# Layer 1's second products one step later, TensorE's order in the beginning rewritten, and the low parts of four late steps on GpSimd

## The edit

`LAG1` goes from 2 to 3: in layer 1 `down` of a step is issued one `up` later, and on ScalarE and VectorE the gate of a step moves one step back as well (`gate_hi`, `gate_lo` of step - 2 ahead of `relu` and `scaled_square` of this step). In the beginning TensorE takes the second attention scores directly behind the first, two groups of dummies become one, the dummies in front of the first steps and one between two transposes are gone, and the products of the first steps are ordered anew. Of the last five low parts of layer 2 the first four go to GpSimd, in a queue of their own, with the same subtraction.

```diff
--- before.py
+++ after.py
@@ -25,7 +25,7 @@
 SCALE = 1.0 / HEAD_DIM ** 0.5
 EPS = 1e-9
 WARM_UP = 9
-LAG1, LAG2 = 2, 3
+LAG1, LAG2 = 3, 3
 
 
 TILES = [(0, 512), (512, 512), (1024, 256), (1280, 512), (1792, 512)]
@@ -321,6 +321,17 @@
             w_lo_first()
             scale_early(2, 2)
 
+
+            def mish_lo(n):
+                w = width(n // KF)
+                pool.wait_ge(g_hi_done, n + 1)
+                pool.wait_ge(g_ready, n)
+                nc.gpsimd.tensor_tensor(g_lo[:, n % 2, 0:w], mish_e[:, n % 4, 0:w], g_hi[:, n % 2, 0:w].bitcast(F32),
+                                        ALU.subtract).then_inc(g_ready, 1)
+
+            for n in range(END - 4, END):
+                mish_lo(n)
+
         @block.tensor
         def _(pe):
             def att_scores(k, which=0):
@@ -471,11 +482,10 @@
             pe.wait_ge(warm_zero, 1)
             hold_clock(WARM_UP)
             att_scores(0, 0)
-            hold_clock(2)
             att_scores(1, 1)
-            hold_clock(2)
+            hold_clock(5)
             att_scores(2, 2)
-            hold_clock(14)
+            hold_clock(13)
             pe.wait_ge(ident_done, 1)
             att_transpose(0, 0)
             att_scores(3, 3)
@@ -485,25 +495,27 @@
             pe.wait_ge(centred, 4)
             hold_clock(2)
             att_values(1, 1)
-            hold_clock(3)
             first_steps_hi(0, 0)
             first_steps_lo(0, 0)
             first_steps_hi(1, 0)
             first_steps_lo(1, 0)
             first_steps_hi(0, 1)
+            att_transpose(2, 2)
             first_steps_hi(1, 1)
-            att_transpose(2, 2)
-            hold_clock(1)
             att_transpose(3, 3)
+            first_steps_lo(0, 1)
             att_values(2, 2)
-            first_steps_lo(0, 1)
             first_steps_lo(1, 1)
             att_values(3, 3)
-            for d in (2, 3):
-                first_steps_hi(0, d)
-                first_steps_lo(0, d)
-                first_steps_hi(1, d)
-                first_steps_lo(1, d)
+
+            first_steps_hi(0, 2)
+            first_steps_hi(1, 2)
+            first_steps_lo(0, 2)
+            first_steps_hi(0, 3)
+            first_steps_lo(0, 3)
+            first_steps_lo(1, 2)
+            first_steps_hi(1, 3)
+            first_steps_lo(1, 3)
             for T in range(2 * NT):
                 lag = LAG1 if T < NT else LAG2
                 for f in range(KF):
@@ -630,15 +642,11 @@
             for T in range(NT):
                 for f in range(KF):
                     step = KF * T + f
-                    if step == 1:
-                        gate_hi(0)
-                    if f < KF - 1:
-                        relu(T, f)
                     if step > 1:
-                        gate_hi(step - 1)
+                        gate_hi(step - 2)
                     if f == KF - 1:
                         split_x(T + 1)
-                        relu(T, f)
+                    relu(T, f)
                     if f == LAG1 - 1 and T > 0:
                         y_out(T - 1, 0)
                         y_out(T - 1, 2)
@@ -650,8 +658,9 @@
                         att_copy(TRANSPOSE_AT[step])
                     if T > 0 and (T, f) in SPLIT_AT:
                         w_hi(SPLIT_AT[T, f])
+            gate_hi(KF * NT - 2)
+            exp_step(KF * NT)
             gate_hi(KF * NT - 1)
-            exp_step(KF * NT)
             for T in range(NT, 2 * NT):
                 for f in range(KF if T < 2 * NT - 1 else KF - 4):
                     n = KF * T + f
@@ -849,15 +858,11 @@
             for T in range(NT):
                 for f in range(KF):
                     step = KF * T + f
-                    if step == 1:
-                        gate_lo(0)
-                    if f < KF - 1:
-                        scaled_square(step)
                     if step > 1:
-                        gate_lo(step - 1)
+                        gate_lo(step - 2)
                     if f == KF - 1:
                         split_x(T + 1)
-                        scaled_square(step)
+                    scaled_square(step)
                     if T == 0 and (T, f) in SPLIT_AT:
                         w_lo(SPLIT_AT[T, f])
                     if f == LAG1 - 1 and T > 0:
@@ -870,7 +875,7 @@
                         normalise(SOFTMAX_AT[step])
                     if T > 0 and (T, f) in SPLIT_AT:
                         w_lo(SPLIT_AT[T, f])
-            gate_lo(KF * NT - 1)
+            gate_lo(KF * NT - 2)
             for T in range(NT, 2 * NT):
                 for f in range(KF if T < 2 * NT - 1 else KF - 3):
                     n = KF * T + f
@@ -882,6 +887,8 @@
                     if n > KF * NT:
                         residual_step(n - 1)
                     den_step(n)
+                    if n == KF * NT:
+                        gate_lo(n - 1)
                     if n > KF * NT:
                         newton_step(n - 1)
                         tanh_step(n - 1)
@@ -891,11 +898,11 @@
                     if T == NT and f == LAG1 - 1:
                         y_out(NT - 1)
 
+
             w_step(END - 2)
             residual_step(END - 3)
             den_step(END - 2)
             newton_step(END - 3)
-            mish_lo(END - 4)
             tanh_step(END - 3)
             w_step(END - 1)
             residual_step(END - 2)
@@ -906,17 +913,15 @@
             tanh_step(END - 2)
             den_step(END)
             residual_step(END - 1)
-            mish_lo(END - 3)
             mish_step(END - 2)
             newton_step(END - 1)
             tanh_step(END - 1)
-            mish_lo(END - 2)
             mish_step(END - 1)
             residual_step(END)
             newton_step(END)
-            mish_lo(END - 1)
             tanh_step(END)
             mish_step(END)
+            dve.wait_ge(g_ready, END)
             mish_lo(END)
 
 
```

## What the kernel has to compute

```python
scores = scale * np.matmul(q_c, k_c.transpose(0, 1, 2, 4, 3))
scores = scores - np.max(scores, axis=-1, keepdims=True)
attn = np.exp(scores)
attn = attn / (np.sum(attn, axis=-1, keepdims=True) + 1e-09)
out = np.matmul(attn, v_c)
...
h = x @ w_in                      # layer 1
r = np.maximum(h, 0.0)
g = s * (r * r) + b
x = g @ w_out
...
h = x @ w_in                      # layer 2
sp = np.where(h > 20.0, h, np.log1p(np.exp(np.minimum(h, 20.0))))
g = h * np.tanh(sp)
return g @ w_out
```

## The kernel as it stood

| | us |
|---|---|
| time, median of 3 runs (839.39 to 839.55) | 839.49 |
| the profiled execution's own time | 839.34 |
| its span in the profile | 837.5 |
| TensorE (PE) busy | 831.4 (99%) |
| VectorE (DVE) busy | 541.1 (65%) |
| ScalarE (ACT) busy | 355.1 (42%) |
| GpSimd (POOL) busy | 6.2 (1%) |

### Its profile

How to read it: one execution, slowest core, us unless ns; L and a number is a source line. 1 busy time by engine, 2 the same in 40 slices (tenths; PEclk the granted TensorE clock), 3 DMA queues, 4 the chain that set the end, 5 groups by cost and what they waited for, 6 DMA issues and landing times.

```text
span 837.5 us, 12387 instructions
## 1 busy us (share of the span) xinstructions
PE 831.4 (99%) x5097; PEld 701.4 (84%) x5097; DVE 541.1 (65%) x922; ACT 355.1 (42%) x619; POOL 6.2 (1%) x10
## 2 busy tenths in 40 slices
PE   8999999999999999999999999999999999999998
PEld 7788888888998888888888888888888888888897
DVE  6756654335546343345558888877887778777886
ACT  4534342223323222333454545544464446444554
POOL 2000000000000000000000000000000000000000
PEclk9999999999999999999999999999999999999999
DMA  9432211001111100012220000100010001000100
GB/s 340 177 117 87 101 38 38 8 32 38 40 39 38 38 14 1 1 47 86 94 76 1 26 25 1 51 1 0 1 51 0 1 1 39 12 2 1 50 2 27
DMA packets 16985, 36.45 MB, mean 44 GB/s; under 512 B 1696, under 2 KB 7584, under 8 KB 16928
## 3 DMA queue, kind: packets, MB, share of 16 engines
q1 hardware_dynamic: 16928, 35.66, 12.4%
HBM read 30.93 MB, written 4.72 MB: 43 GB/s over the span
## 4 chain that ended last, share of the span: by engine, by line
PE 98%; DVE 1%; ACT 0%; issue 0%; DVEq 0%; ACTq 0%
PE sums L437 16%; PE sums L439 16%; PE sums L438 16%; PE pre L417 16%; PE pre L419 15%; PE pre L418 15%; PE pre L370 1%; PE pre L340 1%; PE pre L352 1%; PE pre L469 1%; DVE acts L724 0%; DVE row_max L721 0%; PE pre L390 0%; PE pre L384 0%; PE pre L385 0%; PE sums L370 0%
## 5 line engine op out<-in xcount | busy, mean ns | idle before, releaser
L437 PE MATMUL sums<-g_hi,down_hi 128*128 128x512 f32 (+1 forms) x636 | 236.1, 371 | 0.7 <-DVE g_lo L788 0.7
L439 PE MATMUL sums<-g_hi,down_lo 128*128 128x512 f32 (+1 forms) x636 | 234.4, 369 | 0.0
L438 PE MATMUL sums<-g_lo,down_hi 128*128 128x512 f32 (+1 forms) x636 | 234.4, 369 | 0.0
L417 PE MATMUL pre<-x_hi,up_hi 128*128 128x512 f32 (+1 forms) x632 | 233.7, 370 | 0.1
L419 PE MATMUL pre<-x_hi,up_lo 128*128 128x512 f32 (+1 forms) x632 | 232.4, 368 | 0.0
L418 PE MATMUL pre<-x_lo,up_hi 128*128 128x512 f32 (+1 forms) x632 | 232.3, 368 | 0.0
L775 DVE SCALAR_TENSOR_TENSOR area<-area,s_col 128x512 f32<-128x512 f32 (+1 forms) x80 | 56.0, 700 | 196.3 <-ACT area L581 196.0
L581 ACT ACTIVATE area<-pre 128x512 f32<-128x512 f32 (+1 forms) x80 | 44.3, 554 | 231.3 <-PE pre L419 229.5
L437 PEld LDWEIGHTS sums<-g_hi,down_hi 128*128 128x128 f32 x636 | 119.9, 188 | 21.4 <-DVE g_lo L788 0.9
L439 PEld LDWEIGHTS sums<-g_hi,down_lo 128*128 128x128 f32 x636 | 119.9, 188 | 20.1
L438 PEld LDWEIGHTS sums<-g_lo,down_hi 128*128 128x128 f32 x636 | 119.9, 189 | 19.5
(11 more groups left out here) (85 smaller groups left out, 560.0 us busy)
## 6 DMA issues: line engine op xcount, KB each, us to landing
area<-qk_dram SPq DMA_DIRECT2D x16, 512.0 KB, 3.8
area<-w_in_dram SPq DMA_DIRECT2D x12, 512.0 KB, 3.5
area<-w_out_dram SPq DMA_DIRECT2D x10, 512.0 KB, 3.4
out_dram<-acts SPq DMA_DIRECT2D x16, 256.0 KB, 2.4
area<-v_dram SPq DMA_DIRECT2D x15, 256.0 KB, 4.0
acts<-w_out_dram SPq DMA_DIRECT2D x6, 512.0 KB, 4.6
acts<-w_in_dram SPq DMA_DIRECT2D x4, 512.0 KB, 5.2
acts<-qk_dram SPq DMA_DIRECT2D x2, 512.0 KB, 5.2
```

Source lines behind the costliest of these rows:

```text
L417: nc.tensor.matmul(y, w_hi, xh, start=d == 0, stop=False)
L437: nc.tensor.matmul(y, w_hi, gh, start=f == 0, stop=False)
L438: nc.tensor.matmul(y, w_hi, gl, start=False, stop=False)
L439: last = nc.tensor.matmul(y, w_lo, gh, start=False, stop=f == KF - 1)
```

## A guess before measuring

TensorE was taken as the bound, 831.4 of 837.5 us busy. A 1.25 us gain at the beginning, less about 0.1 at the end, gave net 1.15 to 1.25: 838.3 us, likeliest 838.2; outer cases 837.6 and 842.2 us.

## Timing with the edit

The kernel needs nearly the same time, 0.15% more.

| | before | changed |
|---|---|---|
| time, median (22 runs each) | 839.45 us | 840.70 us |
| ratio, 95% interval | | 1.0015 (1.0008 to 1.0021) |
| the profiled execution's own time | 839.34 us | 840.74 us |
| its span | 837.5 us | 839.0 us |
| TensorE busy | 831.4 us | 830.7 us |

What follows compares the result with a forecast made beforehand.

Steps and rivals of the forecast that it cites:

- worth nothing beyond the start; only the beginning and the end can move: Layers 1 and 2: three steps of lag reorder products without changing their number, so no gain past the start.
- The beginning: Start of the kernel: fewer dummies, reordered products and earlier second scores, 0.64 + 0.21 + 0.23 + 0.17 = 1.25 us gained.
- 0.64 us for the three dummies ahead of the first steps: Beginning: the three dummies at 15.37 last until 16.01, so dropping them gains 0.64 us.
- VectorE's 0.17: Beginning: second scores ahead of the dummies remove VectorE's 0.17 us wait before its second maximum, shortening the chain to first products.
- one dummy and the wait for the first relu: Beginning: a fourth dummy gains 0.21 us; the new order of the last eight groups saves 0.23 spent on relu 0.
- the wait of 0.71 us: End: TensorE's one wait, ending with the low part of g, stays, with 0.0 to 0.2 us on top, about 0.1 lost.
- GpSimd's 256 columns: End: GpSimd's low part estimated at 0.55 to 0.7 us, from 1.04 for 512 columns, over at about 828.2 to 828.4.
- The slower way that was named: Beginning: fewer dummies leave TensorE at half rate for 6 us, adding 3 us; with GpSimd's low parts, 842.2 us.
- the half microsecond at each of two waits: Slower way: GpSimd's four low parts cost as much as its 512-column operation, half a microsecond at each of two waits.

## Review

### Why the prediction was wrong

**The main cause.** The kernel is 1.25 us slower because TensorE waits 1.8 us at the change of layers, for a copy of finished sums that ScalarE's program has behind an exponential which waits for TensorE's own last block. With nothing but those two copies moved ahead of the exponential the kernel took 838.66 us instead of 840.70: 2.04 us, more than the loss.

**The step that failed.** The prediction said that three steps of lag instead of two "should be worth nothing beyond the start; only the beginning and the end can move". It argued from TensorE's waits in the kernel before, where there is none between the beginning and the end, and from the count of products, which doesn't change. Neither says how much slack a wait has that doesn't show. At the change of layers the kernel before had two blocks of `up` products, 5.4 us, between the last `down` of layer 1 and the first of layer 2; the longer lag makes that one block, 2.7 us. The two copies themselves need 1.1 us and would have fitted. But their place in ScalarE's program follows `LAG1`, so they had moved one step down with it: they stood behind the exponential of the next step, which is released by the end of the block that was left. So copies whose input was there at 444.1 and 445.4 us began at 449.89. The trace of before had what was needed to see it: there the copies also ran behind an exponential, and the first of them, the only one that the first `down` product waits for, started at 448.27, took 0.59 us and so was over 0.91 us ahead of that product at 449.77. A copy that comes one block of 2.72 us later is then 1.8 us too late, and 1.8 us is the wait that came. Within layer 1 the same copies stand behind a relu of a block that is already through, and no wait came.

**That the lag was at fault as such** is not so either: with the copies moved, three steps of lag took 838.66 us, and with two steps of lag 838.57 (both with the low parts on GpSimd). The lag bought nothing and cost nothing; its order on ScalarE cost 2.0 us. That much of "worth nothing" was right.

**The beginning.** Forecast at 1.25 us of gain. The first block of `up` behind the first steps started 1.15 us earlier in the changed kernel's trace and 1.21 and 1.23 us earlier in two other kernels with the same beginning; with the copies moved and the low parts back on VectorE the kernel was 1.29 us faster than before (838.12 against 839.41). So the size was right to about 0.1 us, and most of the mechanism. Of the forecast's terms, 0.64 us for the three dummies ahead of the first steps came out as 0.64. VectorE's 0.17 did not: its second maximum came 0.07 us earlier (7.42 for 7.49), since with the wait away it still follows VectorE's work on the first unit, and the first product of the first steps gained 0.64 us in the changed kernel and 0.70 and 0.72 in the other two, so 0.08 at most beside the dummies. A further 0.51 us came between that product and the block behind the first steps, where one dummy and the wait for the first relu had been counted at 0.44. That one term was about 0.1 too large and another 0.07 too small, so that the sum came out nearly right, is luck. How the gain divides among the single edits there was not tried by runs.

**The end.** The prediction had the wait of 0.71 us stay, with about 0.1 us on top. It became 0.95 us, and the step two later waits a little as well. With the low parts back on VectorE the kernel was 0.47 us faster, and 0.54 us where the copies had been moved too. The mis-sized term is GpSimd's 256 columns: scaled down from its 1.04 us for 512 they were put at 0.55 to 0.7 us, and the four took 0.78 to 0.97, against 0.42 on VectorE. What the estimate had put at nothing is VectorE's work beside it: three of the four were issued while a VectorE operation with both inputs in SBUF still had 0.19 to 0.38 us to go, and each ended 0.58 to 0.60 us behind the end of that operation. That they were held by it is read from these times; no run took it away.

**The slower way that was named** (TensorE at half its rate in the thinner beginning) did not come: the granted clock is 1.00 up to 820 us in the traces of both kernels, and the beginning got shorter. Of the half microsecond at each of two waits that it had on top, 0.24 and 0.20 us came.

### What to carry to other kernels

When the lag of a software pipeline grows, count for every buffer handed from one stage to the next how many blocks are left between its last use and its next, and then look in the program of the engine that frees it for an instruction ahead of it that waits for one of those blocks. That no wait shows in the old trace says nothing of the slack; the distance from the release to the use does, and it was 0.91 us here, where the longer lag took away a block of 2.72. Work whose input is ready goes ahead of work that waits for the engine you want to keep busy, and a slower idle engine is no help for a step that the busiest one waits for.

### What the runs showed of the hardware

Splitting off the low part of a weight, a subtraction of 1024 columns, took 2.37 us on GpSimd (at 12.34 in the changed kernel) and 1.22 us on VectorE (at 18.41), 1.94 times as long, with no operation of two SBUF inputs on the other engine beside either. The page "GPSIMD Engine Reference" of the Trainium skill, section "Elementwise — side-by-side cycle accounting", measures 1.96 times for an addition of 2048 columns; the trace agrees. The subtraction of 256 columns at the end took 0.78 to 0.97 us on GpSimd and 0.42 on VectorE, but those lengths are not GpSimd's alone.

The two engines don't run independently of each other. The changed kernel's timeline (POOL is GpSimd):

```profile
824.35 0.88 POOL L329 TENSOR_TENSOR g_lo<-area,g_hi 128x256 fp32r<-128x256 f32 x1 [807.45 <-ACT g_hi L607]
...
824.55 0.97 DVE L823 SCALAR_TENSOR_TENSOR area<-area 128x256 f32<-128x256 f32 x1
...
828.45 0.42 DVE L817 TENSOR_TENSOR area<-area 128x256 f32<-128x256 f32 x1
...
828.67 0.78 POOL L329 TENSOR_TENSOR g_lo<-area,g_hi 128x256 fp32r<-128x256 f32 x1 [3.44 <-ACT g_hi L607]
828.78 0.41 DVE L837 SCALAR_TENSOR_TENSOR area<-area,pre 128x256 f32<-128x256 f32 x1
...
829.11 0.62 DVE L823 SCALAR_TENSOR_TENSOR area<-area 128x256 f32<-128x256 f32 x1
...
829.77 0.43 DVE L830 SCALAR_TENSOR_TENSOR area<-area 128x256 f32<-128x256 f32 x1
829.82 0.97 POOL L329 TENSOR_TENSOR g_lo<-area,g_hi 128x256 fp32r<-128x256 f32 x1 [0.36 <-ACT g_hi L607]
```

VectorE's Newton steps of line 823, with both inputs in SBUF, take 0.42 us otherwise (at 827.10); beside GpSimd's subtraction they take 0.97 and 0.62, and end at 825.52 and 829.73, that is 0.29 and 0.28 us behind GpSimd's ends at 825.23 and 829.45. The product of line 837, which has one input in PSUM (`pre`), ran beside the same subtraction in its usual 0.41. So the first kind was held until GpSimd was through. It goes the other way as well: GpSimd's subtraction at 829.82, issued while line 830 had 0.38 us to go, took 0.97 us, and the one at 828.67, with 0.20 us of line 817 to go, took 0.78; they ended 0.59 and 0.58 us behind the VectorE operation. (The fourth, at 831.80, is like the second: 0.19 us to go, 0.79 us long.) The page "SBUF — State Buffer" of the Trainium skill says in the section "Who interferes with whom" that a VectorE instruction with two SBUF inputs contends with a GpSimd instruction that reads SBUF. It calls the pair of ports that the two share an exclusive lock, and has the order of issue decide who blocks; the trace agrees. How much of the half microsecond at the end is this, and how much GpSimd's own length, no run here separates.

That a ready copy waits behind an instruction that isn't ready is what the idle 1.25 us of ScalarE ahead of the exponential at 448.87 show. The page "PSUM — Partial Sum Buffer" of the Trainium skill, section "Engine vs sequencer instructions", calls the queues of ScalarE, VectorE and GpSimd strict FIFO; the trace agrees.
